# First units of a fused attention and expert kernel: two sum banks, small levels on ScalarE, weight splits and first loads reordered

**Profiler page.** The page is one execution under the profiler, slowest core; times in us unless marked ns, Lnnn a source line. Parts: engine busy times, 40 slices in busy tenths (PEclk is TensorE's granted clock), DMA queues, the critical chain, the costliest instruction groups (busy, mean ns, idle before and its releaser), DMA issues.

```text
span 713.0 us, 14539 instructions
## 1 busy us (share of the span) xinstructions
PE 698.1 (98%) x5713; PEld 597.4 (84%) x5713; DVE 338.3 (47%) x797; ACT 174.1 (24%) x306; POOL 201.2 (28%) x256
## 2 busy tenths in 40 slices
PE   8699999999999999999999999999999999999998
PEld 5599999999998888888888888888878888788886
DVE  6876776767522233242314142433464455645454
ACT  1221111111133111231112321213342324422232
POOL 8797555554435000250000430003500003400000
PEclk9889999999999999999999999999999999999999
DMA  8846643444254000140000330001400002001011
GB/s 234 224 128 192 190 112 100 113 127 119 62 178 134 0 0 0 44 132 0 0 0 0 88 88 0 0 0 31 146 1 0 0 0 66 23 1 44 0 44 44
DMA packets 26398, 47.53 MB, mean 67 GB/s; under 512 B 4160, under 2 KB 15728, under 8 KB 26224
## 3 DMA queue, kind: packets, MB, share of 16 engines
q1 hardware_dynamic: 26352, 46.89, 22.3%
HBM read 43.31 MB, written 2.38 MB: 64 GB/s over the span
## 4 chain that ended last, share of the span: by engine, by line
PE 78%; DMA 6%; POOL 6%; DVE 4%; SPq 3%; issue 3%; ACT 1%; POOLq 0%; DVEq 0%
PE psW L801 9%; PE psW L803 8%; PE psW L802 8%; PE psH L801 7%; PE psH L803 7%; PE psH L802 7%; DMA arena<-in_rows 6%; PE psA L803 6%; PE psA L802 6%; PE psA L801 6%; PE psY L803 4%; PE psY L802 4%; PE psY L801 4%; PE psY L858 2%; PE psA L834 1%
## 5 line engine op out<-in xcount | busy, mean ns | idle before, releaser
L407 POOL TENSOR_TENSOR w_lo<-raw,w_hi 128x768 fp32r<-128x768 f32 x48 | 90.2, 1893 | 351.8 <-ACT w_hi L699 351.8
L801 PE MATMUL psW<-h_hi,w_hi 128*128 128x512 f32 (+1 forms) x384 | 138.2, 360 | 1.9 <-DVE h_lo L668 1.9
L803 PE MATMUL psW<-h_hi,w_lo 128*128 128x512 f32 (+1 forms) x384 | 134.1, 349 | 0.0
L802 PE MATMUL psW<-h_lo,w_hi 128*128 128x512 f32 (+1 forms) x384 | 134.0, 349 | 0.0
L801 PE MATMUL psH<-x,w_hi 128*128 (+1 forms) x324 | 112.1, 346 | 0.0
L802 PE MATMUL psH<-x,w_hi 128*128 (+1 forms) x324 | 111.5, 344 | 0.0
L803 PE MATMUL psH<-x,w_lo 128*128 (+1 forms) x324 | 111.4, 344 | 0.0
L801 PEld LDWEIGHTS psW<-h_hi,w_hi 128*128 128x128 f32 x384 | 72.3, 188 | 15.1 <-issue 2.7
L802 PEld LDWEIGHTS psW<-h_lo,w_hi 128*128 128x128 f32 x384 | 72.4, 189 | 9.3
L803 PEld LDWEIGHTS psW<-h_hi,w_lo 128*128 128x128 f32 x384 | 72.4, 188 | 9.3
L628 DVE SCALAR_TENSOR_TENSOR h_lo<-psA,h_hi 128x512 fp32r<-128x512 f32 x36 | 24.9, 692 | 102.1 <-ACT h_hi L721 102.1
(11 more groups left out here) (110 smaller groups left out, 1039.9 us busy)
## 6 DMA issues: line engine op xcount, KB each, us to landing
raw<-in_w_units SPq DMA_DIRECT2D x48, 384.0 KB, 3.1
arena<-in_rows SPq DMA_DIRECT2D x20, 288.0 KB, 2.9
arena<-in_v_l SPq DMA_DIRECT2D x20, 240.0 KB, 3.3
arena<-p_scratch SPq DMA_DIRECT2D x1, 2304.0 KB, 8.4
out<-acc SPq DMA_DIRECT2D x9, 256.0 KB, 2.1
arena<-in_k_t SPq DMA_DIRECT2D x20, 112.0 KB, 2.0
arena<-in_r_t SPq DMA_DIRECT2D x20, 112.0 KB, 2.6
arena<-in_rows SPq DMA_DIRECT2D x40, 48.0 KB, 2.9
```

The costliest lines, as they stand in the source:

```text
L407: nc.gpsimd.tensor_tensor(w_lo[:, f, :], raw[:, f % RAW, :], w_hi[:, f, :].bitcast(F32), ALU.subtract).then_inc(w_done, 1)
L801: pe.matmul(o, a_hi, b_hi, start=start, stop=False, skip_group_check=True)
L802: pe.matmul(o, a_hi, b_lo, start=False, stop=False, skip_group_check=True)
L803: return pe.matmul(o, a_lo, b_hi, start=False, stop=stop, skip_group_check=True)
```

**Old kernel.**

- median of three runs: 711.1 us (710.87 to 712.61)
- the profiled execution, its time: 714.81 us
- its span on the core: 713.0 us, mean granted clock 0.99
- TensorE busy: 698.1 us (98%)
- VectorE busy: 338.3 us (47%)
- ScalarE busy: 174.1 us (24%)
- GpSimd busy: 201.2 us (28%)
- the chain that ended last, by engine: PE 78%, DMA 6%, POOL 6%, DVE 4%, SyncE's queue 3%

**Computes.**

```python
# r, k, v: (2, 8, 768, 48); w, u: (8, 48)
for t in range(S):
    cur = einsum('bhd,bhe->bhde', u[None] * k[:, :, t], v[:, :, t])
    y[:, :, t] = einsum('bhd,bhde->bhe', r[:, :, t], state + cur)
    state = w[None, :, :, None] * state + einsum('bhd,bhe->bhde', k[:, :, t], v[:, :, t])
x = y.transpose(0, 2, 1, 3).reshape(1536, 384)

p = domain_probs / (domain_probs.sum(-1, keepdims=True) + 1e-09)
for e in range(4):                          # w1: (4, 384, 1024), w2: (4, 1024, 384)
    out += p[:, e:e+1] * (np.maximum(x @ w1[e], 0.0) @ w2[e])

h = out @ w_in                              # (384, 2048)
g = np.where(h > 0.0, h, np.exp(np.minimum(h, 0.0)) - 1.0)
return g @ w_out                            # (2048, 384)
```

**Modification.** The even units' sums go to one bank and the odd units' to another for the first four units, and `am` gets four buffers, so that TensorE issues the next unit's scores before a unit's outputs. For units 1 to 4 the two smallest levels of keys and queries go to ScalarE. VectorE's order in the first four units is rewritten, with the gates first. GpSimd makes a unit's state keys first, then does the weight splits listed for the unit before, then the products; the splits of the first expert are listed a little earlier. A first tile's scaled queries leave out the first part of 64, which has no state. ScalarE issues the loads of the identity, `u` and the first rows, and the other first loads are reordered.

```diff
-WHI_AT = [2, 3, 3, 4, 4, 5, 5, 6]
-WLO_UNIT = [3, 4, 4, 5, 5, 6, 6, 7]
+SMALL = 2
+WHI_AT = [2, 3, 4, 4, 5, 5, 6, 6]
+WLO_UNIT = [3, 3, 4, 4, 5, 5, 6, 6]
-        am = sb("am", [P, 2, LW])
+        am = sb("am", [P, 4, LW])
-            split = 0 < u < GP or u % GP == GP - 1
+            split = 1 < u < GP or u % GP == GP - 1
+        def y_bank(u):
+            return psW2[1] if u < LAG and u % 2 else psY
+        def by_act(u):
+            return 1 <= u <= LAG
 # SyncE
-                sp.wait_ge(xlo_done, GP * t + (GP - 1 if t else 1))
+                sp.wait_ge(xlo_done, GP * t + (GP - 1 if t else 2))
             sp.dma_start(wc[:, :], w_t).then_inc(w_in, 16)
+            sp.dma_start(dpn[:, :, :], dp).then_inc(dp_in, 16)
             load_rk(0)
-            sp.dma_start(un[:, :, :]...)
-            load_nat(0)
-            sp.dma_start(ident[:, :], ident_in).then_inc(ident_got, 16)
             load_rk(1)
...
-            sp.dma_start(dpn[:, :, :], dp).then_inc(dp_in, 16)
-            load_weights(0)
             load_rk(3)
             load_nat(3)
+            load_weights(0)
 # GpSimd
-                nc.gpsimd.tensor_tensor(lvl(r0[:, b, :], SC), lvl(rT[home(v)], SC),
-                                        pw[:, g:g + 1, 0:SC].broadcast_to([DP, PARTS, SC]),
+                lo = int(part(v, 0) == 0)
+                nc.gpsimd.tensor_tensor(lvl(r0[:, b, :], SC)[:, lo:], lvl(rT[home(v)], SC)[:, lo:],
+                                        pw[:, g:g + 1, 0:SC].broadcast_to([DP, PARTS - lo, SC]),
             for v in range(1, NU):
+                wait(pool, nat_in[home(v)], 48 * loads(v))
+                keys_for_states(v)
+                for f in range(U8):
+                    if WLO_UNIT[f] == v - 1:
+                        split(0, f)
                 products(v)
-                keys_for_states(v)
                 queries_for_states(v)
                 values(v)
-                for f in range(U8):
-                    if WLO_UNIT[f] == v:
-                        split(0, f)
 # VectorE
-                for l in range(NL):
+                for l in range(SMALL if by_act(v) else 0, NL):      # keys and queries
-                if a >= 2:
-                    dve.wait_ge(o_mm, a - 1)
+                if a >= 4:
+                    dve.wait_ge(o_mm, a - 3)
             keys(0)
             queries(0)
+            gates()
             dots(0)
             keys(1)
-            for u in range(KS):
-                if 1 <= u <= NU:
+            queries(1)
+            mask(0)
+            mask(1)
+            for u in range(LAG):
+                states(u)
+                mask(2 * u + 2)
+                mask(2 * u + 3)
+                if u:
                     evacuate(u - 1)
-                if u < NU:
+                if u < LAG - 1:
+                    dots(u + 1)
+                    keys(u + 2)
+                    queries(u + 2)
+            for u in range(LAG, KS):
+                if u <= NU:
+                    evacuate(u - 1)
+                if LAG < u < NU:
                     mask(2 * u)
                     mask(2 * u + 1)
+                if u < NU:
                     states(u)
-                if u + 1 < NU:
+                if u == LAG:
+                    dots(u)
+                    keys(u + 1)
+                if u < NU - 1:
                     queries(u + 1)
...
-                    if i == 0 and u + 1 < NU:
+                    if i == 0 and LAG < u < NU - 1:
                         dots(u + 1)
+                if u == LAG:
+                    dots(u + 1)
                 if u + 2 < NU:
                     keys(u + 2)
-                if u == 1:
-                    gates()
 # ScalarE
+            def small_levels(v):
+                b, g = v % 2, v % GP
+                act.wait_ge(rk_in[home(v)], 32 * loads(v))
+                if v >= 2:
+                    act.wait_ge(a_mm, 2 * v - 2)
+                for l in range(SMALL):
+                    n = LV[l]
+                    for e in range(n // 2):
+                        nc.scalar.activation(lvl(kc[:, b, l, :], n // 2)[:, :, e], first(kT[home(v)], n)[:, :, e],
+                                             ACT.Copy, scale=power(g, n // 2 - 1 - e))
+                        ins = nc.scalar.activation(lvl(rs[:, b, l, :], n // 2)[:, :, e],
+                                                   second(rT[home(v)], n)[:, :, e], ACT.Copy, scale=power(g, e))
+                ins.then_inc(small_done, 1)
+            act.dma_start(ident[:, :], ident_in).then_inc(ident_got, 16)
+            act.dma_start(un[:, :, :]...)
+            act.dma_start(nat[0]...)                                # three loads: unit 0's rows
...
+            small_levels(1)
             for u in range(KS):
                 if 1 <= u <= NU:
                     evacuate(u - 1)
+                if by_act(u + 2):
+                    small_levels(u + 2)
...
+                for f in range(U8):                                 # was behind the relu steps
+                    if WHI_AT[f] == u:
+                        high_part(0, f)
 # TensorE
-                    pe.wait_ge(xlo_done, u)
+                    pe.wait_ge(xlo_done, u if u >= LAG else u - 1)
-            warm_up(2)
             scores(0)
             scores(1)
...
                 if u < NU:
+                    if u < LAG:
+                        scores(2 * u + 2)
+                        scores(2 * u + 3)
                     local(2 * u)
                     local(2 * u + 1)
                     output(2 * u)
                     output(2 * u + 1)
-                    if u + 1 < NU:
+                    if LAG <= u < NU - 1:
                         scores(2 * u + 2)
                         scores(2 * u + 3)
```

More of the change, by code:

```diff
@@ L203, in build @@
         rs_done = sem("rs_done")
+        small_done = sem("small_done")
         r0_done = sem("r0_done")
@@ L254, in powers, with power @@
             return psP[0:DP, :].rearrange("p (g n) -> p g n", g=GP)[:, g:g + 1, k * HS:(k + 1) * HS]
+        def power(g, n):
+            return pw[:, g:g + 1, n:n + 1].rearrange("p g n -> p (g n)")
         def heads_of(u):
-            split = 0 < u < GP or u % GP == GP - 1
+            split = 1 < u < GP or u % GP == GP - 1
             return [slice(0, D), slice(HP, DP)] if split else [slice(0, DP)]
@@ L264, in x_unit, with y_unit @@
             return x3[rows, k, :] if qq == 0 else x[rows, k, qq - 1, t * TW:(t + 1) * TW]
-        def y_unit(rows):
-            return psY[rows, 0:TW]
+        def y_bank(u):
+            return psW2[1] if u < LAG and u % 2 else psY
+        def y_unit(u, rows):
+            return y_bank(u)[rows, 0:TW]
+        def by_act(u):
+            return 1 <= u <= LAG
         def added(u, i):
             c, odd = divmod(i, 2)
-            bank, at = (psY, TW) if not odd else (psW2[0], 0) if u <= LAG else (psA[0], LW)
+            bank, at = (y_bank(u), TW) if not odd else (psW2[0], 0) if u <= LAG else (psA[0], LW)
             return bank[:, at + c * D:at + (c + 1) * D]
@@ L304, in load_rk @@
                     sp.wait_ge(r0_done, old + 1)
+                    if by_act(old):
+                        sp.wait_ge(small_done, old)
                 sp.dma_start(kT[b], k_t[v]).then_inc(rk_in[b], 16)
@@ L334, in _ @@
             sp.dma_start(wc[:, :], w_t).then_inc(w_in, 16)
+            sp.dma_start(dpn[:, :, :], dp).then_inc(dp_in, 16)
             load_rk(0)
-            sp.dma_start(un[:, :, :].rearrange("p i d -> p (i d)"), u_row.broadcast_to([P, GP * D2])).then_inc(
-                un_in, 16)
-            load_nat(0)
-            sp.dma_start(ident[:, :], ident_in).then_inc(ident_got, 16)
             load_rk(1)
@@ L502, in queries @@
                 b, g = v % 2, v % GP
-                for l in range(NL):
+                for l in range(SMALL if by_act(v) else 0, NL):
                     n = LV[l]
@@ L519, in mask @@
                 dve.wait_ge(a_mm, a + 1)
-                if a >= 2:
-                    dve.wait_ge(o_mm, a - 1)
+                if a >= 4:
+                    dve.wait_ge(o_mm, a - 3)
                 if a == 0:
                     dve.wait_ge(lmask_got, 16)
-                nc.vector.tensor_tensor(am[:, a % 2, :], psA[a % 2][:, 0:LW], lmask[:, :], ALU.mult).then_inc(
+                nc.vector.tensor_tensor(am[:, a % 4, :], psA[a % 2][:, 0:LW], lmask[:, :], ALU.mult).then_inc(
                     am_done, 1)
@@ L547, in evacuate @@
                 for rows in heads_of(u):
-                    ins = nc.vector.tensor_tensor(x_unit(1, u, rows), y_unit(rows), x_unit(0, u, rows).bitcast(F32),
+                    ins = nc.vector.tensor_tensor(x_unit(1, u, rows), y_unit(u, rows), x_unit(0, u, rows).bitcast(F32),
                                                   ALU.subtract)
@@ L580, in sums @@
                 nc.vector.tensor_tensor(to[:, 2, :], psW2[1][:, 0:TW], p, ALU.mult).then_inc(w0_free, 1)
-            nc.vector.memset(am[:, :, :], 0.0).then_inc(warm, 1)
```

(36 more changed lines are left out.)

**Forecast.** The prediction took a small-step chain through VectorE, GpSimd and TensorE to bound the first four units, then a GpSimd and load loop nearly level with TensorE. Early terms roughly cancel; 711.1 less about 1 gives 710.2 us, range 706.5 to 712.8.

**Effect.** The kernel now needs 1.4% more time.

The changed kernel takes 724.0 us (median of five runs, 722.2 to 725.1), against 712.6 us for the kernel before in the same session (710.9 to 714.5). The ratio is 1.0142, with a 95% interval of 1.0117 to 1.0166: the change makes the kernel slower, by about 10 us by the ratio (the medians lie 11.4 us apart).

The account below looks back on a forecast made before the run.

Parts of the forecast that it names:

- no change: Whole kernel: the forecast outcome, 710.2 us, with a chance of 0.46 against 0.36 for faster and 0.18 for slower.
- these roughly cancel: Start of unit 7's products: GpSimd's earlier start and lower idling offset the added split and uncovered wait, leaving 55 to 56 us.
- one more split ahead of them: GpSimd before unit 7's products: eight weight splits where there were seven, costing about 1.6 us.
- the rows' landing no longer covered: GpSimd before unit 7's products: the last two splits stand behind the wait for unit 7's rows, 2.82 us.
- an earlier and less idle GpSimd: GpSimd before unit 7: first products may start about 1 us sooner and it should idle less, with no size given.
- The prediction's slower case: Loop from unit 7 starts about 3 us later because GpSimd's earlier start does not pay back the costs; 714 us, chance 0.18.
- The early gain: First four units: a shorter chain brings the first expert's first matmul 5 to 8 us earlier, not expected to reach the end.
- an early TensorE would have to wait: Units 7 to 20: TensorE is nearly level with the GpSimd and load loop, so starting earlier it waits for the loop.
- a loop of GpSimd's work and the next rows' load: Units 7 to 20: products, keys, scaled queries, then the next rows' 2.82 us landing; 8.28 us per unit, 107.70 us for 13.
- The 0.6 us that shorter queries were to save: Within the loop from unit 7: four units scale three quarters of their queries, about 0.6 us less.

**Why the prediction was wrong.**

The prediction was no change, 710.2 us; the kernel takes 724.0 us against 712.6, a ratio of 1.0142 (1.0117 to 1.0166).

**The main cause is the new place of the weight splits in GpSimd's order.** They now stand between a unit's rows and its products, and for unit 7 they stand behind two loads that SyncE issues only once unit 6's queries are done. Put alone into the kernel before, this schedule took 719.7 us against 712.9, a ratio of 1.0097 (1.0072 to 1.0122); with it alone taken out of the changed kernel, 724.0 came down to 718.4 us. Before, GpSimd went from unit 6's values to unit 7's products like this (start, us, line, operation, idle before and what ended it):

```profile
51.27 0.59 POOL L453 TENSOR_TENSOR vq<-vv 128x192 f32<-128x192 f32 x1 [0.20 <-PE psY L870]
51.82 3.64 POOL L407 TENSOR_TENSOR w_lo<-raw,w_hi 128x768 fp32r<-128x768 f32 x2
55.42 0.59 POOL L418 TENSOR_TENSOR rk<-arena 128x192 f32<-128x192 f32 x1
```

These rows of the changed kernel show the same stretch:

```profile
55.59 0.59 POOL L466 TENSOR_TENSOR vq<-vv 128x192 f32<-128x192 f32 x1 [0.20 <-POOL vv L458]
59.60 0.59 POOL L441 TENSOR_TENSOR ks<-arena,pn 128x192 f32<-128x192 f32 x1 [3.42 <-DMA arena<-in_rows]
60.15 1.81 POOL L419 TENSOR_TENSOR w_lo<-raw,w_hi 128x768 fp32r<-128x768 f32 x1
62.20 1.83 POOL L419 TENSOR_TENSOR w_lo<-raw,w_hi 128x768 fp32r<-128x768 f32 x1 [0.24 <-ACT w_hi L745]
63.99 0.61 POOL L430 TENSOR_TENSOR rk<-arena 128x192 f32<-128x192 f32 x1
```

In the old order the two splits ran for 3.64 us while the rows were under way, and the products started at 55.42 us. Now the engine idles 3.42 us and does the splits afterwards. Moving the splits ahead of that wait gave nothing (725.0 us), since the last one then waited 4.35 us for weight unit 7, which is issued behind the same rows; with that load issued earlier as well the kernel took 717.9 us, and unit 7 was back at 8.1 us.

**The step that failed is "these roughly cancel".** The prediction named the right place, the start of unit 7's products, and both costs: one more split ahead of them (1.6 us; it took 1.8) and the rows' landing no longer covered (2.82 us; it took 3.42 of waiting and, with the keys of 0.55 and the last split's wait of 0.24, 4.2). It then set against them an earlier and less idle GpSimd, worth about as much. It did not come:

- GpSimd's first products were to start 1 us sooner and started 1.97 us later (9.34 against 7.37). By unit 3's values 0.9 us of that was left.
- GpSimd was to idle less. Behind unit 3's values one wait went away, 0.56 us ahead of unit 6's values, and a longer one came: 1.87 us ahead of unit 4's values, because VectorE's sums of unit 4's products now stand behind unit 3's evacuation (VectorE's reading of its finished sums) and unit 4's states.
- 0.9, 1.87, the extra split of 1.8 and the 4.2 us, less the 0.56 us, make 8.2, of 8.57 us measured (63.99 less 55.42).

The prediction's slower case was this one, but with 3 us for it and 714 us, so even that was undersized, by the terms that were booked as gains.

**VectorE's order is the second cause.** VectorE now sums unit 4's products, which GpSimd's values need, only behind unit 3's evacuation and unit 4's states. With the old schedule of the splits put back GpSimd waited 3.38 us for these sums and the kernel took 718.4 us; with the sums also moved ahead of the evacuation, the wait was 0.21 us and the kernel took 715.75. In the changed kernel the two causes meet at unit 5: its products stand behind two splits and start at 43.70 us, VectorE stands still for them (5.08 us) and with it the masks that TensorE needs, and unit 5 takes 12.05 us instead of 8.10. With either cause alone unit 5 takes 8.1 us: 42.81 to 50.92 us with only the new splits in the kernel before, 46.38 to 54.48 with only the old splits put back. VectorE's waits in the changed kernel, 36 to 72 us (for what, us in total, times, longest):

```profile
DVE q L528 <- POOL rk L434: 10.8, 3, 5.1
```

**TensorE's clock adds to both waits.** TensorE waits 2.52 us in unit 5, up to 47.86 us, and 2.99 us in unit 7, up to 68.49 us. The matmuls that end the two waits are these (start, us, line, operation, idle before and what ended it):

```profile
47.86 0.28 PE L874 MATMUL psY<-acc,ks 64*48 64x48 f32 x1 [2.52 <-DVE am L538]
68.49 0.28 PE L874 MATMUL psY<-arena,ks 64*48 64x48 f32 x1 [2.99 <-DVE am L538]
```

Late in each wait the granted clock falls from 1.00 to 0.50 (1.2 GHz of 2.4), and it is back at 1.00 only at 51.1 and 71.5 us; a 128x256 matmul of the first expert takes 0.21 us at the lower clock and 0.12 us at the higher. Working at half the clock for about 3.1 us costs an estimated 1.5 to 1.6 us each time. Waits and clock make about 8.6 us, near the 8.3 us lost in units 5 to 7 (3.95, 0.48 and 3.88). With the splits ahead of the wait and weight unit 7 loaded earlier, TensorE has no such wait in unit 7, and the clock stays at 1.00 there.

**The early gain was oversized.** The first expert's first matmul was to come 5 to 8 us earlier, and came 1.2 us earlier (35.98 against 37.15). Even that may be the clock: before, unit 3's output matmuls ran at a granted clock of 0.50 and took 3.6 us (31.16 to 34.77), and in the changed kernel at 1.00 and took 2.2 us (31.60 to 33.83). Two things on the chain to that matmul work against it. The first keys come 3.9 us later (8.59 against 4.69 us), and TensorE stands still for 2.36 us at 26.40 us, which it did not before and which the profile puts down to nothing. Putting the first loads back brings the first keys forward again, but TensorE then stands still twice, for 2.55 and 2.49 us, and that kernel took 722.7 us, within the spread of the changed one.

**That an early TensorE would have to wait was not tested.** From unit 7 on the prediction saw a loop of GpSimd's work and the next rows' load as the limit, nearly level with TensorE, and expected a TensorE that starts earlier to wait for it. TensorE does wait, 6.8 us between 37 and 110 us and not at all there before. But it was only 1.26 us early at unit 4, while unit 7's products came 8.57 us late; so the waits show a late loop and not an early TensorE. The units behind take 8.1 us in both kernels, and what was lost by unit 7 stayed lost: 7.05 us there and 7.5 at the end. The 0.6 us that shorter queries were to save on the way did not show either (130.1 us from unit 7 to the last one, against 129.7). Over the kernel before, the changed one and the six variants, the last unit's copy comes in the order of unit 7's products (55.42 to 65.06 us, and 197.15 to 206.28). That is an order and not a proof for each of them: with only the old splits put back, the time was lost by unit 4.

**What stays open.** With the old splits and the sums' place both put back, 0.35% (0.18 to 0.52) is left. Its trace has unit 4 finished 1.6 us late and TensorE at a granted clock of 0.50 from 30 to 43 us, against 30 to 41 us before. At equal clock, on few executions, nothing is left that can be told from the spread: its five executions at a mean granted clock of 0.990 took 714.0 to 716.7 us, and the two of the kernel before at 0.990, of 13 in that session, took 714.7 and 715.4. Ten of those 13 had 0.995 and took 710.8 to 713.2 us. The clock also bears on the 4 us between the 7.4 us of the two profiled executions and the 11.4 of the medians: both profiled executions had 0.990, where most of the kernel before had 0.995 and the changed kernel's five had 0.983 to 0.990. The waits in the changed kernel explain a part of its lower clock; why the kernels differ in it ahead of unit 4 is not shown. The sums moved with the new splits left in place were not run, and the second bank, the smaller levels on ScalarE and the four buffers of `am` were not taken out one by one.

**What to carry to other kernels.**

Work in an engine's queue that seems to be in the way may be covering a load: before moving it, look at what the engine would wait for in its place, and when that load is issued. In kernels whose stages run nearly level, price a reorder at each unit's hand-over, for every engine that it makes wait, and book an expected saving of idle time only when the row that ends the idle time moves as well. A reduction that another engine waits for belongs as early in its queue as its inputs allow; here one such move was worth 2.65 us. Count a wait of TensorE at more than its length where the clock falls behind it, as it did twice here.

**What the runs showed of the hardware.**

Issuing the first loads from two engines did not land them sooner. VectorE's first keys waited for unit 0's queries (start, us, line, operation, idle before):

```profile
8.59 1.08 DVE L510 TENSOR_TENSOR arena<-arena,psP 112x128 f32<-112x128 f32 x5 [4.12 <-DMA arena<-in_r_t]
```

In the chain of the changed kernel that load takes 6.32 us from issue on; the median of these loads in the first 12 us is 6.4 us, and was 3.0 with all on SyncE, while the bytes moved in those 12 us are about the same, 2.40 and 2.49 MB. The Trainium skill's page "DMA: Bandwidth & Descriptors", section "Issuing engines are not separate DMA queues", says that loads started by different engines interleave on the same 16 DMA engines and save only the time to issue; the trace agrees, with 6.4 us beside 3.0. The order of the loads changed as well, so how much of this is due to the second engine is not shown; with both put back the median is 2.5 us.

TensorE stands for 2.2 to 2.6 us in the middle of an early unit's output matmuls in the changed kernel and in the five runs made from it, in one place or two, and nowhere in the kernel before or in that kernel with the new splits alone. The profile names no releaser:

```profile
28.76 0.43 PE L918 MATMUL psY<-am,lead_vl 64*48 64x64 f32 x8 [2.36 <-issue]
```

What holds it was not found.
